# Linear attention, dense feed-forward and routed experts on one core: a chunk's last two down steps moved into the next chunk, and the opening re-ordered

## What was changed

- A chunk's down(14) and down(15) are issued in steps 0 and 1 of the next chunk, at the place where down(f - 2) stands in the other steps. The low half of step 15 is made after the next chunk's first clamp, and `xbuf` is copied and stored (`x_rows`) by ACT in step 1 of the next chunk. The squares and their sums move back by one step. The buffers `mid` and `g_p` (three each) are indexed through the chunks.
- The last four tiles (20 to 23) have no `update` and no `next_state`; waits that named them now name tile 19, and `make_y` waits for v by itself.
- Opening: `tab_k` is copied by DVE after `causal(0)`, not by ACT ahead of the first diagonals; the order of DVE's opening is changed; `scale_k(4)` waits for `u_done` of tile 1 and for `tr_done(3)`, no longer for `u_done(3)`; `own_sum(4)` moves behind step 0's sum, `next_state(2)` and `(3)` ahead of it.
- The low halves of `w_out` are made at even f; ACT splits `w_out` piece 0 in the opening and the others at odd f.
- Expert table: squares at f = 5, root at 6, `emb_norms` at 9, `emb_rows` at 13, `emb_turn` at 14, `emb_turned` in step 0 of chunk 1.

The diff, cut to its core:

```diff
+        LAST = NTILE - B
@@ SP, load_v
-                    wait(sp, "u_done", it - B)
+                    wait(sp, "u_done", min(it - B, LAST - 1))
@@ ACT, opening
-                act.wait_ge(flipped, 1)
-                act.activation(flat(tab_k[:, :, :]), l_ps[:, 0:HD], ACT.Copy).then_inc(tab_k_done, 1)
...
                 split_win(1)
+                split_wout(0)
@@ ACT, chunk loop
+                def x_rows(c):
                     if c:
                         act.wait_ge(xT_stored, c * 16)
                     wait(act, "lt_done", c - 1)
                     for kk in range(KD):
                         if kk < KD - 1:
                             wait(act, "x_ready", c, kk + 1)
                         else:
                             wait(act, "g_used", c)
                         raises(act.activation(xbuf[:, kk], x_ps[kk][:, :], ACT.Copy), "x_out")
                     wait(act, "x_out", c)
                     act.dma_start(xT_dram[c], ...)
...
-                        if c == 0 and f % 2 == 0:
-                            split_wout(f // 2)
-                        if c == 0 and f % 2 == 1 and f < NF1 - 3:
-                            split_win(f // 2 + 2)
+                        if c == 0 and f % 2 == 1 and f < NF1 - 1:
+                            split_wout(f // 2 + 1)
+                            if f < NF1 - 3:
+                                split_win(f // 2 + 2)
...
-                        if c == 0 and f == 11:
+                        if c == 0 and f == 6:
                             act.wait_ge(e_step, 2)
                             act.activation(e_root[:, :], e_ss[:, :], ACT.Sqrt).then_inc(e_rooted, 1)
-                        if c and 1 <= f <= KD:
-                            square_x(c - 1, f - 1)
+                        if c and f == 1:
+                            x_rows(c - 1)
+                        if c and 2 <= f <= KD + 1:
+                            square_x(c - 1, f - 2)
+                x_rows(NC - 1)
@@ DVE
                 def scale_r(it):
-                    wait(dve, "tr_done", it - 1)
+                    wait(dve, "tr_done", 1 if it == B else it - 1)
                 def scale_k(it):
-                    wait(dve, "u_done", it - 1)
+                    wait(dve, "u_done", 1 if it == B else min(it, LAST) - 1)
+                    wait(dve, "tr_done", it - 1)
...
                 causal(0)
+                dve.wait_ge(flipped, 1)
+                dve.tensor_copy(flat(tab_k[:, :, :]), l_ps[:, 0:HD]).then_inc(tab_k_done, 1)
+                own_sum(2)
+                causal(1)
+                dve.wait_ge(tab_k_done, 1)
+                scale_k_late(0)
                 scaled_turned(3)
-                own_sum(2)
-                scale_k_late(0)
-                causal(1)
                 rows_low(0)
                 own_sum(3)
+                causal(2)
                 scale_k_late(1)
-                causal(2)
                 rows_low(1)
                 next_state(0)
                 causal(3)
+                win_low(0)
+                rows_low(2)
                 scale_k_late(2)
-                rows_low(2)
                 scale_k_late(3)
-                win_low(0)
                 rows_low(3)
                 next_state(1)
                 scale_r(B)
                 scale_k(B)
-                own_sum(B)
@@ DVE, chunk loop
                         if attn and f % 4 == 3:
-                            next_state(it)
+                            if it < LAST:
+                                next_state(it)
                             rows_low(it)
...
                         if f:
-                            g_low(f - 1)
+                            g_low(c, f - 1)
+                        elif c:
+                            g_low(c - 1, NF1 - 1)
+                        if c == 0 and f == 0:
+                            next_state(2)
+                            next_state(3)
                         wait(dve, "squared", c, f + 1)
                         g_sum
                         if attn and f % 4 == 1:
                             causal(it)
+                        if c == 0 and f == 0:
+                            own_sum(B)
...
-                        if c == 0 and f % 2 == 0 and f < NF1 - 2:
-                            win_low(f // 2 + 1)
-                        if c == 0 and f % 2 == 1:
+                        if c == 0 and f % 2 == 0:
+                            if f < NF1 - 2:
+                                win_low(f // 2 + 1)
                             wout_low(f // 2)
...
-                        if c and f in (3, 5):
-                            sum_squares(c - 1, f // 2)
+                        if c and f in (4, 6):
+                            sum_squares(c - 1, f // 2 - 1)
@@ PE, chunk loop
                             if f % 4 == 2:
-                                update(it)
+                                if it < LAST:
+                                    update(it)
                                 make_y(it)
-                        if c == 0 and f == 13:
+                        if c == 0 and f == 14:
                             emb_turn()
...
                         if f >= 2:
-                            down(f - 2)
+                            down(c, f - 2)
+                        elif c:
+                            down(c - 1, NF1 - 2 + f)
-                    down(NF1 - 2)
-                    down(NF1 - 1)
+                down(NC - 1, NF1 - 2)
+                down(NC - 1, NF1 - 1)
```

More of the change, by code:

```diff
@@ L514, in _ @@
                     act.dma_start(xT_dram[c], xbuf[:, :, :].rearrange("p k t -> p (k t)")).then_inc(xT_stored, 16)
+                for c in range(NC):
+                    attn = c < NC - 1
+                    for f in range(NF1):
+                        it = (c + 1) * B + f // 4
+                        at = c * NF1 + f
+                        if attn and f % 4 == 3:
+                            rows_y(it)
+                        wait(act, "clamped", c, f + 1)
+                        wait(act, "g_sum", c, f - 1)
+                        raises(act.activation(above[:, f % 2], h_ps[f % 2][:, :], ACT.Relu, bias=minus_one[:, :]), "over")
+                        raises(act.activation(mid[:, at % NM], mid[:, at % NM], ACT.Square, bias=half_col[:, :], scale=0.5), "squared")
+                        if attn and f % 4 == 0:
+                            turned_rk(it)
+                        wait(act, "g_sum", c, f + 1)
+                        wait(act, "g_used", c, f + 1 - NG)
+                        raises(act.activation(g_p[:, at % NG, 0], mid[:, at % NM], ACT.Copy), "g_hi")
+                        if c == 0 and f % 2 == 1 and f < NF1 - 1:
+                            split_wout(f // 2 + 1)
+                            if f < NF1 - 3:
+                                split_win(f // 2 + 2)
+                        if c == 0 and f % 4 == 0:
+                            own_diagonal(it, range(H // 2 if f else 0, H))
+                        if c == 0 and f % 4 == 3 and f < NF1 - 1:
+                            own_diagonal(it + 1, range(H // 2))
+                        if c == 0 and f == 6:
+                            act.wait_ge(e_step, 2)
+                            act.activation(e_root[:, :], e_ss[:, :], ACT.Sqrt).then_inc(e_rooted, 1)
+                        if c and f == 1:
[3 more added lines that the diff above has]
+                x_rows(NC - 1)
                 for kk in range(KD):
@@ L741, in _ @@
                             logits_out(c - 1)
-                    g_low(NF1 - 1)
+                g_low(NC - 1, NF1 - 1)
                 logits_t(NC - 1)
@@ L757, in turn_rk @@
                     elif it > B:
-                        wait(pe, "stated", it - 1)
+                        wait(pe, "stated", min(it, LAST) - 1)
                         wait(pe, "x_lo", it - 1)
@@ L883, in emb_turn, with down @@
                     pe.matmul(l_ps[0:1, KD * E:KD * E + KD], ones[:, 0:1], in_range[:, :], start=True, stop=True).then_inc(e_turned, 1)
+                def down(c, f):
+                    at = c * NF1 + f
+                    wait(pe, "g_lo", c, f + 1)
+                    if c == 0 and f == 0:
+                        wait(pe, "stated", 3)
+                    if c == 0 and f % 2 == 0:
+                        pe.wait_ge(wout_halved, f // 2 + 1)
+                    for kk in range(KD):
+                        cols = slice(kk * P, (kk + 1) * P)
+                        if f == 0:
+                            wait(pe, "x_out", c - 1, kk + 1)
+                        for n, (a, b) in enumerate(PASSES):
+                            last = pe.matmul(x_ps[kk][:, :], (wout_hi, wout_lo)[a][:, f, cols], g_p[:, at % NG, b],
+                                             start=(f == 0 and n == 0), stop=(f == NF1 - 1 and n == 2))
+                        if f == NF1 - 1 and kk < KD - 1:
+                            raises(last, "x_ready")
+                    raises(last, "g_used")
```

(16 more changed lines are left out.)

51 lines of the change are left out of this document (16 added, 35 removed).

## What the kernel has to compute

```python
# r, k, v: (4, 8, 768, 48); w, u: (8, 48)
for t in range(S):                                  # per batch and head, state (48 x 48)
    cur = (u * k_t) v_t^T
    y_t = r_t (state + cur)
    state = w * state + k_t v_t^T
x = y as (3072, 384)
h = x @ w_in                                        # 384 -> 2048
g = where(h >= 1, h, where(h <= -1, 0, (h + 1)**2 / 4))
x = g @ w_out                                       # 2048 -> 384
# router: cosine similarity of x with 8 expert rows, argmax, softmax gate
out[rows of expert e] = gate * (relu(x @ w1[e]) @ w2[e])
```

## The kernel as it stood

| what | value |
|---|---|
| three runs | 801.74, 798.58, 801.46 us, median 801.46 us |
| the profiled execution | 799.54 us; its span 797.8 us |
| PE busy | 736.2 us, 92% of the span |
| DVE, ACT, POOL busy | 416.2 us (52%), 312.4 us (39%), 116.8 us (15%) |
| mean granted TensorE clock | 0.975 of full speed |

### Profiler output for the unedited kernel

How to read it: one execution, slowest core, us unless ns; L and a number is a source line. 1 busy time by engine, 2 the same in 40 slices (tenths; PEclk the granted TensorE clock), 3 DMA queues, 4 the chain that set the end, 5 groups by cost and what they waited for, 6 DMA issues and landing times. The chain is left out here.

```text
span 797.8 us, 12843 instructions
## 1 busy us (share of the span) xinstructions
PE 736.2 (92%) x4979; PEld 616.6 (77%) x4980; DVE 416.2 (52%) x694; ACT 312.4 (39%) x546; POOL 116.8 (15%) x149
## 2 busy tenths in 40 slices
PE   5789988999999999999999999999359999999995
PEld 4667766788878887788878788888159998999995
DVE  4767775565756564665656563644354322223232
ACT  2465753543454443543454343644333112122120
POOL 7200012022222222012222200000160000000000
PEclk9999999999999999999999999999769999999998
DMA  8891111111121111111110001000350202202021
GB/s 151 217 223 36 31 21 31 50 31 30 30 61 30 30 31 45 45 21 31 30 40 1 2 1 40 1 1 1 120 200 1 80 4 77 80 1 79 0 79 39
DMA packets 88316, 40.36 MB, mean 51 GB/s; under 512 B 77112, under 2 KB 84928, under 8 KB 88256
## 3 DMA queue, kind: packets, MB, share of 16 engines
q1 hardware_dynamic: 86400, 34.61, 17.5%
q10 hardware_dynamic: 1856, 4.93, 1.6%
HBM read 30.10 MB, written 9.44 MB: 50 GB/s over the span
## 5 line engine op out<-in xcount | busy, mean ns | idle before, releaser
L899 PE MATMUL x_ps<-g_p,wout_hi 128*128 128x512 f32 x576 | 187.1, 406 | 10.2 <-DVE wout_lo L654 7.4
L915 PE MATMUL h_ps<-x0T,win_hi 128*128 128x512 f32 x576 | 179.7, 393 | 2.6 <-DVE x0T L629 2.1
L484 ACT ACTIVATE above<-h_ps,minus_one 128x512 f32<-128x512 f32 x96 | 66.0, 688 | 194.4 <-DVE mid L710 193.9
L899 PEld LDWEIGHTS x_ps<-g_p,wout_hi 128*128 128x128 f32 x576 | 104.4, 190 | 39.9 <-issue 13.6
L710 DVE TENSOR_SCALAR mid<-h_ps 128x512 f32<-128x512 f32 x96 | 66.2, 690 | 124.9 <-PE h_ps L915 124.7
L915 PEld LDWEIGHTS h_ps<-x0T,win_hi 128*128 128x128 f32 x576 | 107.4, 189 | 26.0 <-DVE x0T L629 2.4
L1449 PE MATMUL ch_ps<-x_p,w_p 128*128 128x512 f32 x432 | 108.4, 398 | 12.1 <-DVE w_p L1515 12.1
L899 PE MATMUL x_ps<-g_p,wout_lo 128*128 128x512 f32 x288 | 113.5, 394 | 0.0
L915 PE MATMUL h_ps<-x0T,win_lo 128*128 128x512 f32 x288 | 112.6, 391 | 0.0
L714 DVE TENSOR_TENSOR mid<-mid,above 128x512 f32<-128x512 f32 x96 | 72.2, 753 | 73.3 <-ACT mid L485 73.3
L1438 PE MATMUL cy_ps<-w_p,h_p 128*128 128x384 f32 x576 | 107.8, 336 | 0.0
(11 more groups left out here) (212 smaller groups left out, 637.8 us busy)
## 6 DMA issues: line engine op xcount, KB each, us to landing
xr<-xT_scratch SPq DMA_DIRECT2D x8, 768.0 KB, 4.9
rkv<-in_v SPq DMA_DIRECT2D x24, 192.0 KB, 2.9
xT_scratch<-xbuf ACTq DMA_DIRECT2D x6, 768.0 KB, 3.3
out<-acc SPq DMA_DIRECT2D x12, 384.0 KB, 2.5
rkv<-in_r SPq DMA_DIRECT2D x20, 192.0 KB, 2.9
rkv<-in_k SPq DMA_DIRECT2D x20, 192.0 KB, 3.3
win_raw<-in_moe_w_in SPq DMA_DIRECT2D x48, 64.0 KB, 3.1
wout_raw<-in_moe_w_out SPq DMA_DIRECT2D x4, 768.0 KB, 6.9
```

The costliest lines, as they stand in the source:

```text
L484: raises(act.activation(above[:, f % 2], h_ps[f % 2][:, :], ACT.Relu, bias=minus_one[:, :]), "over")
L899: last = pe.matmul(x_ps[kk][:, :], (wout_hi, wout_lo)[a][:, f, cols], g_p[:, f % NG, b], start=(f == 0 and n == 0), stop=(f == NF1 - 1 and ...
L915: last = pe.matmul(h_ps[f % 2][:, :], (win_hi, win_lo)[a][:, f // QF, kk, cols], x0T[:, c % 2, b, kk], start=(kk == 0 and n == 0), stop=(k ...
```

## Timing with the edit

The edit saved 3.5% of the run time.

The changed kernel takes 772.61 us in the median (770.68 to 773.14), the kernel before, timed beside it, 800.13 (798.58 to 801.74): ratio 0.9653, interval 0.9620 to 0.9686, so 27.5 us less. The profiled execution of the changed kernel took 772.40 us with a span of 770.3. The forecast was 772.5. Part of that closeness is luck: the gain was forecast as 28.9 us and counted from a median of 801.46, which with a fourth run became 800.13.

A forecast was written before the change was run, and what follows sets the result against it. TensorE's queue, its waits and low-clock stretches set the end; gains 3.8 + 14.6 + 6.1 + 0.6 + 3.8 = 28.9 us take the profiled 799.54 to 770.6, the median from 801.46 to 772.5; range 768.5 to 779.

The forecast's parts named there:

- Opening, 3.8 us: Up to tile 4's update: first up at 31.2, update at 43.3 instead of 47.10; gain 3.8 us, bounds 2.5 and 5.
- I take no low stretch: Opening: idle near 2 us before tile 4's update brings no low clock; 1.65 us kept for the range.
- The collision of 0.7 us: Opening: one k scaling on VectorE lengthened beside a GpSimd product, 0.7 us kept in the sum.
- The worst case taken from the Trainium skill: Opening: two full blocks of VectorE by GpSimd products of 1.0 us would give 773.8 instead of 772.5.
- split_wout(0) hidden, with 1.6 us to spare: ACT's queue ahead of chunk 0: data land by 30.1 or 31.9, ACT arrives at 30.4, must be free at 34.3.
- Chunk 0, 86.7 us from tile 4 to 8: Between the updates of tiles 4 and 8: 101.32 us become 86.7, a gain of 14.6 us.
- Edges, 6.1 and 0.6: Chunk edges: 2.04 us each after chunks 1 to 3, 6.1 in all; 0.6 us after chunk 4.
- Rival 2: Edges keep their waits, as x_rows or low half 15 replaces the removed wait: 8.7 us lost, 781.2; chance 0.08.
- No update, 3.8: Last four tiles: leaving out the update saves 0.96 us of TensorE queue each, 3.8 us; bounds 0 and 3.8.
- Rival 3: Last four tiles: leaving out the update shortens nothing, as causal ends last: 776.3; chance 0.03.
- Rival 4: 20 inner tiles: small waits bring one low-clock stretch each, 33 us, so slower at 805.5; chance 0.02.
- The experts' stage, taken as untouched: Experts' stretch at the end, 227 us: not touched by the change and stays as it is.

The follow-up runs named there:

- experiment 3: Changed kernel with the old opening (VectorE's order, tab_k on ACT, wait for update(3), own_sum and next_state where they were): 775.11 us, 0.9716 of before.
- experiment 1: Changed kernel with the last four tiles' update and next_state put back: 773.46 us, 0.9685 of the kernel before.
- experiment 11: The changed kernel itself once more, on the chip of other versions, as their measure: 772.14 us, 0.9659 of the kernel before.
- experiment 7: Changed kernel with 16 unused transposes after make_y(3), ahead of the first up: 770.04 us, 0.9619 of the kernel before.
- experiment 5: Changed kernel with the expert table's work where it was (squares at step 10, root at 11): 776.42 us, 0.9693 of the kernel before.
- experiment 12: Changed kernel with the expert table's work at its old place, but squares at step 9 and root at 10: 775.31 us, 0.9700 of the kernel before.
- experiment 2: Changed kernel with the old chunk edges (down(14), down(15), xbuf copies, low half 15 ahead of the next first up): 781.24 us, 0.9788 of before.
- experiment 6: Kernel before with the new chunk edges alone: 787.95 us, 0.9847 of the kernel before.
- experiment 4: Changed kernel with w_out's low halves at odd steps again, splits at even steps, none in the opening: 779.05 us, 0.9752 of the kernel before.
- experiment 8: Changed kernel with causal(4) ahead of step 1's sum on VectorE, in chunk 0 alone: 770.88 us, 0.9626 of the kernel before.
- experiment 9: Changed kernel with 16 unused transposes ahead of the first up and causal(4) ahead of step 1's sum: 769.12 us, 0.9623 of the kernel before.

## Looking back

### Why the prediction was right, point by point

- **What bounds it:** TensorE's queue and its waits. Right: every term was read off as a distance between the same instructions, and in chunks 1 to 4 TensorE now shows no idle time.
- **Opening, 3.8 us:** the mechanism and the size hold where the clock stays up (46.43 to 42.66, experiments 3 and 1). First up: 31.2 forecast, 30.91 found; tile 4's update: 43.3 forecast, 42.66 to 43.14 found without a low-clock stretch. The durations listed for the chain add up to 42.6; the forecast's 43.3 holds 0.7 that no term names. In the profiled execution it is 44.36, and the step that failed is "I take no low stretch": one fell on the first up, behind 1.90 us of idle. The prediction kept it in the range. It looked for the risk at the later wait, by the size of idle times; its own rows spoke against that, since the 1.23 us of the earlier trace rows had been followed by one. By the clocks of the single runs the stretch is there in eight of ten runs of the changed kernel (see below), so taking none was the less likely case.
- **The collision of 0.7 us:** it came, once, in the two k scalings of this row, 1.36 us for two beside a GpSimd product of 1.61, where four others in the opening take 1.00:

```profile
29.03 1.36 DVE L598 TENSOR_TENSOR ks<-ks,tab_k 128x384 f32<-128x384 f32 x2
```
```profile
27.89 1.61 POOL L261 TENSOR_TENSOR ruk<-ruk,rkv 128x384 f32<-128x384 f32 x1
```

  Two twins take 1.0 us; so 0.4 was lost here and 0.6 by GpSimd, which lay beside VectorE's low half of w_in. The worst case taken from the Trainium skill, SBUF — State Buffer, "Who interferes with whom", two full blocks of VectorE, did not come. That either side can be the one that waits, as the section also says ("Issue order, not op shape, decides who blocks"), this pair of rows fits. It is not there in every execution: the changed kernel's other profile (experiment 11) has no k scaling above 0.61 us, where the longer one here took 0.89.
- **split_wout(0) hidden, with 1.6 us to spare:** right in effect. Forecast were the data by 30.1 or 31.9 and ACT ready at 30.4; here ACT waited 1.28 us for the load, in the profiles of experiments 1 and 7 not at all (it started at 30.08 and 30.25):

```profile
31.57 0.85 ACT L420 ACTIVATE wout_hi<-wout_raw 128x768 fp32r<-128x768 f32 x1 [1.28 <-DMA wout_raw<-in_moe_w_out]
...
35.39 0.69 ACT L499 ACTIVATE above<-h_ps,minus_one 128x512 f32<-128x512 f32 x1 [2.98 <-DVE mid L723]
```

  It was done by 32.4 and `above` started at 35.39, after another idle time: still 3 us to spare in this profile.
- **Chunk 0, 86.7 us from tile 4 to 8:** 86.44 found. Its parts interact: the root and the small operations cost 4.0 us beside the low-clock stretch if they alone are left in place (experiment 5: 27.26 - 21.58 - 1.65 = 4.0; experiment 12: 2.5), not the 1.4 that the wait of 1.23 had suggested. One reason is a delay that another wait had covered, the other that w_out's low half moved in ahead of them. The sum did not need this, since all parts were changed together; a forecast for a part would have failed.
- **Edges, 6.1 and 0.6:** 6.0 and 0.7. x_rows delays nothing: no wait is shown at any edge. Rival 2 is out by experiments 2 and 6.
- **No update, 3.8:** 3.5, by 0.87 a tile in place of 0.96. Rival 3 is out.
- **Rival 4 (a low stretch per tile):** chunks 1 to 4 ran at 1.00 throughout.
- **The experts' stage, taken as untouched:** it was. The 0.4 us that it lost in this pair of profiles come from where the low clock began, which differs between executions of one kernel.
- **Range:** the lower end adds up to 768.8, not 768.5 (772.5 - 0.7 - 1.05 - 1.9); nothing hangs on it.

### What to carry to other kernels

Take distances between the same instruction of successive tiles: they hold the true loss of a wait, which idle times of overlapping matmuls understate, and they add up. Before pricing a wait by its idle time, ask what else it covers: removing or leaving one of several waits at a place has its price from the whole chain (the table load, hidden behind a wait of 1.43, showed as 1.36 once that was gone), and one wait may be removed by either of two edits. Where TensorE must idle, cheap unused matmuls ahead of the next burst are worth a try: here 16 and 84 transposes, with one re-ordered operation, gave 5 us.

### What the runs showed of the hardware

**The low clock is not set by the size of the last idle time.** The wait of 1.23 us for the expert rows was followed by it in the kernel before and not in experiment 6. With the new opening, the wait at the first up was followed by it in five of eight profiles (1.88 to 2.35 us of idle: the changed kernel, experiments 4, 8, 11, 12) and not in three (1.90, 1.55, 1.56: experiments 1, 2, 5). With the old opening that wait, of 2.11 to 2.23 us, was followed by it in none of three profiles (the kernel before, experiments 3 and 6); there it came behind the update of tile 4, in all three. A wait of 2.24 us in experiment 4 went without. What decides stays open.

**Behind filling it did not come.** At the first up it was absent in three of three profiles with transposes ahead of it. The mean granted clock of every single run says more, since a profile without a low stretch before the experts has 0.981 or 0.982 and one with a single such stretch 0.979 or less. Ten runs of the changed kernel have 0.981 twice, in its two fastest runs (770.6 and 770.7 us), and 0.978 or 0.979 eight times; the eleven runs of experiments 7 and 9 have 0.980 or 0.981. Against this as a full account: experiment 1, with nothing changed ahead of the first up, has 0.981 in all four runs without filling.

**The low stretch at the experts' start has a fixed length and no fixed place.** Taken over its whole course, the granted clock is at 0.50 for 23.9 us in twelve of the thirteen profiles without filling there, and for 27.3 in the other (experiment 5). Here are the kernel before, the changed kernel, and the changed kernel in experiment 11, each from where the clock fell to where it rose:

```profile
566.90:590.70 23.80, 4.78 (x11) 3.23 (x12) 11.67 (x32) 5.13 (x8) 13.54 (x20) 0.50 0.61 203
```
```profile
540.20:564.00 23.80, 6.20 (x15) 4.34 (x16) 12.29 (x33) 6.30 (x10) 14.88 (x20) 0.50 0.67 225
```
```profile
537.50:561.30 23.80, 3.98 (x10) 2.39 (x11) 11.95 (x33) 5.25 (x8) 12.34 (x20) 0.50 0.53 177
```

It begins between 0.5 us before the end of stage_ab's last matmul and 2.8 us behind it, and so reaches 2.8 to 6.0 us into the experts' matmuls, 4.0 in the kernel before, 5.5 and 2.8 in the two profiles of the changed one. Each us of this costs half. What sets the beginning stays open.
